# Dense pieces that follow the halves of a batch, 256 and 128 tokens, in place of three pieces of 256

**Profiler page.** How to read it: one execution, slowest core, us unless ns; L and a number is a source line. 1 busy time by engine, 2 the same in 40 slices (tenths; PEclk the granted TensorE clock), 3 DMA queues, 4 the chain that set the end, 5 groups by cost and what they waited for, 6 DMA issues and landing times. The chain is left out here.

```text
span 1345.7 us, 31413 instructions
## 1 busy us (share of the span) xinstructions
PE 1200.3 (89%) x11393; PEld 927.8 (69%) x11394; DVE 849.0 (63%) x1471; ACT 676.5 (50%) x1203; POOL 514.2 (38%) x713
## 2 busy tenths in 40 slices
PE   1357879999999899999899999999989999999997
PEld 0247767767776667667667777777688887777885
DVE  6977978988988889989889986411152222222221
ACT  4555567576676666866766856433212222222220
POOL 2356557556366355465575551100012111112111
PEclk9755769999999999999999999999999999999999
DMA  3812222121212130322121210000179230110000
GB/s 93 254 37 47 45 53 45 44 59 39 70 41 66 26 80 19 74 63 55 33 75 28 54 31 22 1 22 12 60 253 338 100 122 31 32 33 28 26 18 4
DMA packets 124756, 85.18 MB, mean 63 GB/s; under 512 B 86056, under 2 KB 118902, under 8 KB 124240
## 3 DMA queue, kind: packets, MB, share of 16 engines
q1 hardware_dynamic: 120656, 74.00, 19.8%
q0 software_dynamic: 3968, 9.45, 2.2%
HBM read 70.63 MB, written 10.81 MB: 61 GB/s over the span
## 5 line engine op out<-in xcount | busy, mean ns | idle before, releaser
L1026 PE MATMUL ph<-xT,w_in_sb 128*128 128x256 f32 x1152 | 275.2, 387 | 0.4 <-DVE gT L1255 0.3
L1009 PE MATMUL acc<-w_out_sb,gT 128*128 128x392 f32 x768 | 274.4, 495 | 0.0
L1206 DVE TENSOR_TENSOR feat<-feat,decay 96x1536 f32<-96x1536 f32 x112 | 205.9, 1838 | 51.4 <-PE sc L935 47.1
L1026 PEld LDWEIGHTS ph<-xT,w_in_sb 128*128 128x128 f32 x1152 | 212.4, 191 | 32.8 <-issue 0.9
L1009 PEld LDWEIGHTS acc<-w_out_sb,gT 128*128 128x128 f32 x768 | 141.0, 190 | 77.2
L1604 PEld LDWEIGHTS p<-xgT,step_w 128*128 128x128 f32 x1488 | 170.9, 192 | 10.0 <-DVE xgT L1723 2.3
L1604 PE MATMUL p<-xgT,step_w 128*128 128x128 f32 x1488 | 171.4, 275 | 1.8 <-DVE xgT L1723 1.8
L1615 PE MATMUL po<-ring,hidT 128*128 x496 | 164.9, 486 | 0.0
L389 POOL TENSOR_TENSOR scan<-total 128x64 f32<-128x64 f32 (+4 forms) x105 | 74.2, 706 | 235.1 <-ACT total L685 223.2
L1547 ACT ACTIVATE hidT<-p 128x512 f32<-128x512 f32 x62 | 36.5, 588 | 227.3 <-PE p L1604 227.3
L609 POOL COPY attn<-near 32x384 f32<-32x384 f32 x64 | 92.5, 1445 | 145.2 <-DVE near L1212 142.4
(11 more groups left out here) (197 smaller groups left out, 2008.2 us busy)
## 6 DMA issues: line engine op xcount, KB each, us to landing
ring<-in_moe_w SPq DMA_DIRECT2D x16, 1536.0 KB, 13.4
ra<-in_a_re SPq DMA_DIRECT2D x32, 144.0 KB, 2.9
ra<-in_a_im SPq DMA_DIRECT2D x32, 144.0 KB, 3.0
rq<-in_q SPq DMA_DIRECT2D x32, 144.0 KB, 3.0
rk<-in_k SPq DMA_DIRECT2D x32, 144.0 KB, 3.0
rows<-in_q SPq DMA_DIRECT2D x64, 72.0 KB, 2.3
rows<-in_k SPq DMA_DIRECT2D x64, 72.0 KB, 2.3
vt<-in_v SPq DMA_DIRECT2D x64, 72.0 KB, 2.3
```

The costliest lines, as they stand in the source:

```text
L1009: mm = pe.matmul(acc[t][:, 0:DM + NE], gT[:, par, f2 * TP + t * P:f2 * TP + (t + 1) * P], w_out_sb[:, 2 * j + f2, :], start=(j == 0 and f2 ...
L1026: mm = pe.matmul(ph[par][:, f2 * TP:(f2 + 1) * TP], w_in_sb[:, kk, (2 * j + f2) * P:(2 * j + f2 + 1) * P], xT[:, kk, p * TP:(p + 1) * TP], ...
L1206: nc.vector.tensor_mul(both, both, factor).then_inc(updated, 1)
```

**Old kernel.**

| | before |
|---|---|
| median of the runs | 1348.9 us |
| profiled execution | 1347.73 us |
| its span | 1345.7 us |
| TensorE busy | 1200.3 us (89%) |
| VectorE / ScalarE / GpSimd busy | 849.0 / 676.5 / 514.2 us |
| 150 to 200 us: TensorE busy, granted clock | 38.84 us, 0.62 |
| 900 to 925 us: TensorE busy, granted clock | 25.00 us, 1.00 |
| an up matmul (128 x 256), a down matmul (128 x 392), each one's time | 387 ns, 495 ns |
| x2 rows to memory, issue to landing | 2.0 us |

**Task.**

```python
# attention: q, k, v, a_re, a_im are (4 batches, 8 heads, 768 tokens, 48)
for t in range(S):                                  # per batch and head; a is first clamped to modulus 0.999
    S_re, S_im = ar * S_re - ai * S_im + outer(k[t], v[t]), ar * S_im + ai * S_re
    y[t] = q[t] @ S_re
x = y.transpose(0, 2, 1, 3).reshape(3072, 384)      # tokens x (heads * 48)
# dense
h = x @ w_in                                        # 384 -> 2048
x = (maximum(h, 0) + log1p(exp(-abs(h)))) @ w_out   # softplus, 2048 -> 384
# experts
logits = x @ w_gate + modality_bias[modality_id]    # 8 experts
e = argmax(logits); gate = softmax(logits)[e]
out[token] = gate * (relu(x[token] @ w1[e]) @ w2[e])   # 384 -> 1024 -> 384
```

**Change tried.** Each half of a batch has now twelve groups: eight for a long piece (its first 256 tokens, 256 hidden columns a group) and four for a short piece (its last 128 tokens, 512 hidden columns a group, into one accumulator). The first group of a half runs as the second group of the unit right behind that half; the tail holds 13 groups. An `up` of a short group has 12 products of 128 tokens for 6 of 256; its `down` has 4 products as before. The compositions run in units 0 and 1 of the first batch, the last one at the start of unit 2. The buffer for dense rows has three tiles in place of two, and the experts' output buffers share it.

```diff
-PB = S // TP
-FG = FF // (2 * P)
+HT = HS // P
+LONG, SHORT = FF // (2 * P), FF // (4 * P)
+HG = LONG + SHORT
-GU = PB * FG // UB
+GU = 2 * HG // UB
...
 def group(b, u, i):
-    n = GU * u + i - LAG - FG * (PB - 1)
+    n = GU * u + i - LAG - HG
...
-    return b * (PB * FG) + n
+    return b * (2 * HG) + n
 
 def place_of(u, i):
-    at = FG + GU * u + i - LAG
-    return at // FG, at % FG
+    at = HG + GU * u + i - LAG
+    return at // HG, at % HG
...
 def ends_piece(b, u, i):
+    end = {2: (0, 1), LONG + 2: (1, 0), HG + 2: (1, 1), HG + LONG + 2: (2, 0)}.get(GU * u + i - LAG)
...
+COMPOSED = {(0, 2): (0,), (0, 3): (1,), (0, 4): (2,), (0, 5): (3, 4, 5, 6), (2, 0): (16,)}
+COMPOSED.update({(1, i): (7 + i,) for i in range(9)})
...
-            def take_x2(m):
-                wait(act, x2_out, m * 32 + 16)
-                act.wait_ge(g_used, (m + 1) * FG + FREE)
-                for t in range(2):
+            def take_x2(h, short):
+                wait(act, x2_out, h * (16 * HT) + 16)
+                act.wait_ge(g_used, h * HG + (HG if short else LONG) + FREE)
+                for t in tiles_of(short):
...
 def down:
-                for f2 in halves:
-                    for t in range(2):
-                        mm = pe.matmul(acc[t][:, 0:DM + NE], gT[:, par, f2 * TP + t * P:f2 * TP + (t + 1) * P],
-                                       w_out_sb[:, 2 * j + f2, :], start=(j == 0 and f2 == 0),
-                                       stop=(j == FG - 1 and f2 == 1))
+                    if j == LONG:
+                        wait(pe, x2_ready, h * HT + HT - 1 + FREE)
+                for half in halves:
+                    if j < LONG:
+                        for t in range(2):
+                            mm = pe.matmul(acc[t][:, 0:DM + NE], gT[:, par, half * TP + t * P:half * TP + (t + 1) * P],
+                                           w_out_sb[:, 2 * j + half, :], start=(j == 0 and half == 0),
+                                           stop=(j == LONG - 1 and half == 1))
+                    else:
+                        for f in (2 * half, 2 * half + 1):
+                            mm = pe.matmul(acc[0][:, 0:DM + NE], gT[:, par, f * P:(f + 1) * P],
+                                           w_out_sb[:, 4 * (j - LONG) + f, :], start=(j == LONG and f == 0),
+                                           stop=(j == HG - 1 and f == 3))
...
 def up:
-                for f2 in halves:
-                    for kk in range(KD):
-                        mm = pe.matmul(ph[par][:, f2 * TP:(f2 + 1) * TP],
-                                       w_in_sb[:, kk, (2 * j + f2) * P:(2 * j + f2 + 1) * P],
-                                       xT[:, kk, p * TP:(p + 1) * TP], start=(kk == 0), stop=(kk == KD - 1))
+                per, wide = (1, TP) if j < LONG else (2, P)
+                f0 = 2 * j if j < LONG else 4 * (j - LONG)
+                s0 = half_at * HS + (0 if j < LONG else TP)
+                for half in halves:
+                    for f in range(per * half, per * half + per):
+                        for kk in range(KD):
+                            mm = pe.matmul(ph[par][:, f * wide:(f + 1) * wide],
+                                           w_in_sb[:, kk, (f0 + f) * P:(f0 + f + 1) * P],
+                                           xT[:, kk, s0:s0 + wide], start=(kk == 0), stop=(kk == KD - 1))
...
-                                arrived = (b * UB + (0 if k < PB else 2)) * 80
+                                arrived = (b * UB + (0 if k < 2 else 2)) * 80
...
             def tail():
-                for n in range((B - 1) * PB * FG + FG - LAG, B * PB * FG + 2):
+                for n in range(2 * B * HG - HG - LAG, 2 * B * HG + 2):
...
-        o_sb = [sb(f"o_sb{i}", [P, DM]) for i in range(2)]
-        cmp = o_sb[1]
+        o_sb = [x2_sb[:, i, :] for i in range(2)]
+        cmp = hidT[1]
...
-        nc.sbuf_tensor("x2_sb", [P, 2, DM], F32) as x2_sb,
+        nc.sbuf_tensor("x2_sb", [P, HT, DM], F32) as x2_sb,
```

More of the change, by code:

```diff
@@ L72 @@
 ACT_PREP = "squares root1 root2 offset tot double squares r0 r1 r2 r3 pre root1 root2 q0 q1 q2 q3 k0 k1 k2 k3 p1 offset tot1"
-ACT_SLOT = ("w0 p2 tot1 w1 soft x1 w2 p3 w3 soft squares w4 p4 double soft x3 root1 w5 p5 pre r0 r1 soft root2 w6 r2 r3 soft b6 w7 "
+ACT_SLOT = ("w0 p2 tot1 w1 soft w2 p3 w3 soft squares w4 p4 double soft x3 root1 w5 p5 pre r0 r1 soft root2 w6 r2 r3 soft b6 w7 "
             "q0 q1 q2 q3 b7 k0 k1 x5 w8 k2 k3 keys0 keys1 p1 keys2 keys3 cross0 cross1 soft tot offset y0 y1")
@@ L93, in group, with tiles_of @@
 def group(b, u, i):
-    n = GU * u + i - LAG - FG * (PB - 1)
+    n = GU * u + i - LAG - HG
     if isinstance(b, int) and b == 0 and n < 0:
         return None
-    return b * (PB * FG) + n
+    return b * (2 * HG) + n
 def place_of(u, i):
-    at = FG + GU * u + i - LAG
-    return at // FG, at % FG
+    at = HG + GU * u + i - LAG
+    return at // HG, at % HG
 def ends_piece(b, u, i):
-    if isinstance(b, int) and b == 0:
-        return None
-    at = GU * u + i - LAG
-    return {2: 0, FG + 2: 1, 2 * FG + 2: 2}.get(at)
+    end = {2: (0, 1), LONG + 2: (1, 0), HG + 2: (1, 1), HG + LONG + 2: (2, 0)}.get(GU * u + i - LAG)
+    if end is None or (isinstance(b, int) and b == 0 and end[0] < 2):
+        return None
+    return 2 * (b - 1) + end[0], end[1]
+def tiles_of(short):
+    return (HT - 1,) if short else tuple(range(HT - 1))
 def is_last(b, u):
@@ L131, in slot_turns @@
     return b * (UB * SLOT_TURNS) + PREP_TURNS + SLOT_TURNS * u - (1 if is_last(b, u) else 0)
+COMPOSED = {(0, 2): (0,), (0, 3): (1,), (0, 4): (2,), (0, 5): (3, 4, 5, 6), (2, 0): (16,)}
+COMPOSED.update({(1, i): (7 + i,) for i in range(9)})
 def composed(b, u, word):
-    i = 9 * (u - 1) + int(word[1:])
-    return i if isinstance(b, int) and b == 0 and u in (1, 2) and i <= FF // P else None
+    return COMPOSED.get((u, int(word[1:])), ()) if isinstance(b, int) and b == 0 else ()
 def later(b, u):
@@ L508, in place_y @@
                 s0 = half_of(u) * HS
-                read = {0: group(b, 1, 2 + LAG), 2: group(b, 2, 4 + LAG)}.get(u)
+                read = {0: b * (2 * HG) - HG, 2: b * (2 * HG)}.get(u)
                 if read is not None:
@@ L521, in place_y, with store_piece @@
                                          ys[p0:p0 + r1 - r0, h // 2, :]).then_inc(y_in, 16)
-            def store_piece(m):
-                for t in range(2):
-                    wait(sp, x2_ready, m * 2 + t + 1 + FREE, sp_passed)
-                    sp.dma_start(x2_dram[bass.ds(m * TP + t * P, P), :], x2_sb[:, t, :]).then_inc(x2_out, 16)
+            def store_piece(h, short):
+                for t in tiles_of(short):
+                    wait(sp, x2_ready, h * HT + t + 1 + FREE, sp_passed)
+                    sp.dma_start(x2_dram[bass.ds((h * HT + t) * P, P), :], x2_sb[:, t, :]).then_inc(x2_out, 16)
             sp.sem_inc(x2_out, 16)
@@ L555, in body @@
                         if ends_piece(b, u, i) is not None:
-                            store_piece((b - 1) * PB + ends_piece(b, u, i))
+                            store_piece(*ends_piece(b, u, i))
                     if third:
@@ L562, in tail @@
             def tail():
-                for p in range(PB):
-                    store_piece((B - 1) * PB + p)
+                for h, short in ((2 * B - 2, 1), (2 * B - 1, 0), (2 * B - 1, 1)):
+                    store_piece(h, short)
                 sp.wait_ge(small_in, 32)
@@ L765, in soft @@
                 act.activation(e, e, ACT.Ln, bias=1.0).then_inc(soft_done, 1)
-            def take_x2(m):
-                wait(act, x2_out, m * 32 + 16)
-                act.wait_ge(g_used, (m + 1) * FG + FREE)
-                for t in range(2):
-                    act.activation(x2_sb[:, t, :], acc[t][:, 0:DM], ACT.Copy)
-                    act.activation(logits[:, bass.ds(m * (2 * NE) + t * NE, NE)], acc[t][:, DM:DM + NE], ACT.Copy
+            def take_x2(h, short):
+                wait(act, x2_out, h * (16 * HT) + 16)
+                act.wait_ge(g_used, h * HG + (HG if short else LONG) + FREE)
+                for t in tiles_of(short):
+                    act.activation(x2_sb[:, t, :], acc[t % 2][:, 0:DM], ACT.Copy)
+                    act.activation(logits[:, bass.ds(h * (HT * NE) + t * NE, NE)], acc[t % 2][:, DM:DM + NE], ACT.Copy
                                    ).then_inc(x2_ready, 1)
@@ L801, in stages @@
                         if m is not None:
-                            take_x2((b - 1) * PB + m)
+                            take_x2(*m)
                     elif word[0] == "w":
-                        if composed(b, u, word) is not None:
-                            take_weights(composed(b, u, word))
+                        for f in composed(b, u, word):
+                            take_weights(f)
                     elif word == "squares":
@@ L871, in tail @@
             def tail():
-                for n in range((B - 1) * PB * FG + FG - LAG, B * PB * FG):
```

(47 more changed lines are left out.)

**Outcome.** Run time went down by 1.4%.

The kernel after took 1328.38 us, the median of 4 runs (1326.94 to 1329.77), against 1348.3 us for the kernel before in the same comparison (1345.71 to 1350.91, 4 runs). The ratio is 0.9861, with a 95% interval of 0.9842 to 0.9879: faster by 19.9 us. The profiled executions took 1329.77 and 1347.73 us; their spans of 1327.7 and 1345.7 us differ by 18.0 us.

A forecast was written before the change was run, and what follows sets the result against it. The prediction took TensorE as the bound where the change acts, with nothing to hide behind in the tail. It summed 1348.9 - 21.0 + 3 + 1 + 2 + 2 = 1335.9 us, leaned lower to 1335, range 1328 to 1343.

The forecast's parts named there:

- Four groups fewer in the tail: Behind the last attention unit, 13 groups instead of 17 at 5.24 us each were to take 21.0 us off the end.
- The four groups put into the third unit of the first batch: In that 50.6 us unit, idle time and the clock's return were to absorb much of 21 us, leaving 3 us longer.
- The compositions in the first unit: Seven compositions were to fit between its levels, which wait for VectorE and GpSimd: 0 to 2 us, counted as 1.
- Short groups: 24 matmuls of 128 columns were to take 2.76 us against 2.69 for 12 of 256; 32 groups cost 2 us together.
- Outputs that come too late for the second `up` of every other unit: That up needs outputs just made by the unit before; some of eight places may wait a microsecond, 2 us together.

**Why the prediction was right, and which of its terms were too large.**

The main cause of the 19.9 us is the shorter tail. Behind the last attention unit TensorE works through dense groups back to back, with nothing to hide them, and the experts wait for the last. The change leaves 13 groups there where 17 were, and that stretch went from 99.21 to 78.73 us, 20.48 less. With the groups put four places later and all else kept, the kernel took 1352.5 us against 1345.7 of the kernel before on that chip, so nothing of the gain was left; two places later it took 1339.3, with 15 groups and 89.26 us in that stretch. Moving the compositions (the products w_out x w_gate) a unit sooner alone gave 1.0008 of the time before (0.9989 to 1.0028).

Step by step:

- Four groups fewer in the tail, 21.0 us: right, 20.48 measured. The 0.5 us lacking is the cost of the five short groups there, 0.09 us each.
- The four groups put into the third unit of the first batch, 3 us: about half to two thirds of that. The third unit itself took 50.45 us where it took 50.57. But one `down` of these groups runs in the fourth unit, which the prediction left out; it took 50.60 us for 48.95. Both together are 1.5 us longer (101.05 for 99.52), and 1.9 us longer than in the kernel with the groups four places later and all else kept (99.14). What made the place cheap is what the prediction named: idle time, and the clock. Its granted share from 160 to 210 us rose from 0.66 to 0.93, and was 0.69 with the groups four places later. TensorE still waited 3.65 us there for GpSimd's totals (5.37 before). The compositions' leaving gave little: moved alone, they made the third unit 2.3 us shorter (48.23) and the fourth 1.6 us longer (50.53).
- The compositions in the first unit, 1 us: no cost seen. The second unit started at 108.56 us instead of 109.86, and in the four other kernels with early compositions between 108.2 and 109.5. The clock from 50 to 100 us was 0.60 for 0.52 before. The third unit started 1.5 us earlier, which made up for what the groups cost by 258.66 us. That may be chance: the second unit, with the same work everywhere, took 49.0 to 49.3 us in four kernels and 51.28 and 53.70 in two.
- Short groups, 2 us together: 24 matmuls of 128 columns take 2.68 us from start to start (940.00 - 937.32) where twelve of 256 take 2.59. That makes 0.09 us a group, close to the 0.07 forecast, and 2.9 us for 32. In the units it is paid too: the sixth and seventh together became 0.4 us longer, the tenth and eleventh 0.5, with four short groups in each pair. Under "TensorE: Matmul & The Clock Gate", section "Wait — 56ns, not 53.3ns?", the Trainium skill gives a fixed cost of about 2.5 ns per matmul at full clock; as an estimate from that page, the twelve more would cost 0.03 us. The trace has 0.09, and it decides.
- Outputs that come too late for the second `up` of every other unit, 2 us: nearly none. The prediction took its times from a unit whose second `up` does not need them, but the order is the same in those that do. In the third unit of the second batch the last transfer was issued by 368.31 us and the `up` started at 370.45, at most 0.03 us late; in that of the third batch it was 0.14 us. Over six such places the `up` came 0.3 us late in all. At the two named first the margin is about nil.

The four terms set against the gain summed to 8 us. By the end of the tail the profiled executions show 1.2 of them: 0.71 at the last unit, and the 0.5 in the tail. The terms that the trace lets one name come to more, 1.5 for the groups, up to 2.9 for the short ones and 0.3 for the outputs; the earlier start of the third unit and shorter units later on hid the rest, and chance can have a share in both. The sum said 1335.9 us, the forecast 1335; the time of 1328.4 us lies only 0.4 us above the lower end of the range of 1328 to 1343, so that it fell inside is partly luck. In the profiled execution 1.77 us were given back behind the tail, which no term had.

Two things stay open. With the groups four places later, the shapes and the early compositions alone made the kernel 6.7 us slower than the kernel before (ratio 1.0049, 1.0031 to 1.0068), more than the terms above give. Its profiled execution is 5.2 us longer in span: 2.2 less up to the fifth unit, 5.1 more from there to the last one, 0.6 in the tail and 1.8 behind it. Of the 5.1 us 3.4 lie in the eighth and ninth unit (112.58 for 109.17 us), where the program's loop steps from one batch to the next. Why the kernel after does not pay as much is not shown. Nor is it shown that work in the third unit costs as little with any filler: TensorE's part of four groups, added there without shortening the tail, made the kernel 6.6 us slower by ratio than the early compositions alone (9.5 by the medians), of which 4.0 us lie in the third and fourth unit of its trace.

**What to carry to other kernels.**

Where a pipeline has a filled middle and a tail of one engine alone, the start of the filler work counts as much as its amount: each piece that can start earlier, in units where that engine still has slack, comes off the end at its full cost (5.27 us a group here). Cut the pieces along the dependence that sets the earliest start (here a half of 384 tokens), even if the last piece is of a less convenient shape, when a row of the trace shows that shape to cost little (0.09 us a group here). When estimating what the earlier units charge for it, count both the engine's idle time and a granted clock below 1.00 that may rise with the work, and add up the unit behind as well: here the cost showed there (1.65 us in the fourth unit) and not in the unit that was filled. A shift of 1 or 2 us in such units needs more than one trace of each kernel.

**What the runs showed of the hardware that was not expected.**

- Between the last `down` and the experts, the same 48 small matmuls took 5.54 us in four profiled executions and 8.56 and 8.23 us in the two others (the kernel after, and the one with groups four places later), since the clock had fallen to its lower level there (from 965 to 975 us the kernel after was granted 0.63 on average). Those two have the longest stretches behind the tail, 379.64 and 379.62 us, against 375.81 to 377.87.
- At the loop's step from the second batch to the third, TensorE stood idle with nothing that the profile could name as releaser, for 2.77 us in the kernel before, 2.68 after, 4.24 with the early compositions and 4.03 with the groups four places later. The `up` next to it ran at the lower clock for a part (4.54 us instead of 2.86 in the kernel before). A change of 2 or 3 us in one profiled execution of this kernel can be no more than that.
